# Routing rounds with seven digit steps, ties settled by running counts

### What does this kernel compute?

```python
logits = x @ w_gate                  # 2304 tokens, 8 experts, cap = 288
order = np.argsort(-logits.flatten())
for idx in order:
    tok, e = idx // E, idx % E
    if assigned[tok] >= 0 or counts[e] >= cap:
        continue
    assigned[tok] = e
    counts[e] += 1
...
h = np.maximum(x[mask] @ w1[e], 0.0)    # mask = assigned == e
out[mask] = h @ w2[e]
```

### Which lines change?

Equal keys are no longer kept apart by the token's digits. The rounds have ND = 7 digit steps, six of 32 values and the last of 4. The token's digits, their tables and the ranks of experts go. At the end of a round, bidders above the threshold (`above`) and those exactly at it (`tied`) are formed separately; all of `above` are taken, and of `tied` as many as there is room for, in order of partition and tile: PE adds the tied ones on earlier partitions (matrix `before`), and a running count along the tiles (`tensor_tensor_scan` on DVE) numbers them. The first best expert of a token is found by a running count too (`counted`). Placed tokens are masked through their key (`holding`, `lifted`). The remainder is kept in `y` (bf16), with one update `z = y + digit` for a step in place of `w` and `z`. The set-up has 9 linked instructions in place of 13. `tensor_tensor_scan(out, a, b, 0, mult, add)` computes state = a * state + b from element to element.

```diff
-        KG = 32
         DIGITS = [(27, 31), (22, 31), (17, 31), (12, 31), (7, 31), (2, 31), (0, 3)]
-        LD = len(DIGITS)
-        KS = [KG] * 8 + [16]
-        ND = len(KS)
-        IDMAX = 4095
+        KS = [m + 1 for _, m in DIGITS]
+        ND = len(DIGITS)
+        KG = max(KS)
+        RADIX = float(KG)
...
+        fresh_e = sb("fresh_e", [P, NT, E], BF16)
+        fresh_t = sb("fresh_t", [P, E, NT + 1], BF16)
...
+        lift = sb("lift", [P, NT])
         flip = sb("flip", [P, NT], I32)
...
+        count = sb("count", [P, NT, E])
+        after = at["low"]
+        at["low"] = shared
+        spot = sb("spot", [P, E, NT + 1])
...
+        won = sb("won", [P, 2, E, NT + 1])
+        wonsum = sb("wonsum", [P, 2, E], BF16)
...
-            nc.gpsimd.iota(erank[:, :], pattern=[[-1, E]], base=E, channel_multiplier=0,
-                           allow_small_or_imprecise_dtypes=True).then_inc(s_const, 1)
+            nc.gpsimd.memset(fresh_e[:, :, :], 1.0).then_inc(s_const, 1)
...
-            link(nc.vector.tensor_scalar(flip[:, :], token[:, :], -1.0, float(IDMAX), ALU.mult, ALU.add))
-            link(nc.vector.tensor_scalar(tokbits[:, 0, :], flip[:, :], 9, None, ALU.logical_shift_right))
-            link(nc.vector.tensor_scalar(tokbits[:, 1, :], flip[:, :], 4, 31, ALU.logical_shift_right, ALU.bitwise_and))
-            link(nc.vector.tensor_scalar(tokbits[:, 2, :], flip[:, :], 15, None, ALU.bitwise_and))
-            link(nc.vector.memset(dconst[:, :, :], 1 / KG))
-            link(nc.vector.tensor_scalar(dconst[:, LD - 1:ND, :], tokbits[:, :, :], 1.0, 1 / KG, ALU.add, ALU.mult))
+            link(nc.vector.memset(fresh_e[:, :, 0:1], 0.0))
+            link(nc.vector.memset(fresh_t[:, :, :], 1.0))
+            link(nc.vector.memset(fresh_t[:, :, 0:1], 0.0))
             link(nc.vector.memset(y[:, :], 0.0))
-            link(nc.vector.tensor_copy(digit[:, LD:ND, :], dconst[:, LD:ND, :]))
-            link(nc.vector.memset(free[:, :], 1.0))
+            link(nc.vector.memset(won[:, :, :, :], 0.0))
             link(nc.vector.memset(room[:, :], float(CAP)))
...
-        CHOOSE = 7
-        STEPS = CHOOSE + 2 + LD + 2 + 4 * ND - 2 + 9
+        STEPS = 11 + ND + (3 * ND - 1) + 12
...
+            def keys():
+                return nc.vector.tensor_reduce(out=key[:, :], in_=open_logit[:, :, :], axis=AX, op=ALU.max)
+
+            def holding():
+                return nc.vector.tensor_reduce(out=held[:, :], in_=owner[:, :, :], axis=AX, op=ALU.add)
+
+
+            def lifted():
+                return nc.vector.scalar_tensor_tensor(lift[:, :], held[:, :], -FULL, key[:, :], ALU.mult, ALU.add)
+
             def is_best():
                 return nc.vector.tensor_tensor(best[:, :, :], open_logit[:, :, :],
-                                               key[:, :].unsqueeze(2).to_broadcast([P, NT, E]), ALU.is_equal)
-
-            def ranked():
-                return nc.vector.tensor_tensor(best[:, :, :], best[:, :, :],
-                                               erank[:, :].unsqueeze(1).to_broadcast([P, NT, E]), ALU.mult)
-
-            def first_rank():
-                return nc.vector.tensor_reduce(out=besti[:, :], in_=best[:, :, :], axis=AX, op=ALU.max)
-
-            def is_first():
-                return nc.vector.tensor_tensor(best[:, :, :], best[:, :, :],
-                                               besti[:, :].unsqueeze(2).to_broadcast([P, NT, E]), ALU.is_equal)
+                                               lift[:, :].unsqueeze(2).to_broadcast([P, NT, E]), ALU.is_equal)
+
+
+            def counted():
+                return nc.vector.tensor_tensor_scan(count[:, :, :].rearrange("p t e -> p (t e)"),
+                                                    fresh_e[:, :, :].rearrange("p t e -> p (t e)"),
+                                                    best[:, :, :].rearrange("p t e -> p (t e)"), 0.0, ALU.mult, ALU.add)
 
             def chosen():
-                return nc.vector.tensor_tensor(choice[:, :, :], best[:, :, :],
-                                               free[:, :].unsqueeze(2).to_broadcast([P, NT, E]), ALU.mult)
+                return nc.vector.scalar_tensor_tensor(choice[:, :, :], count[:, :, :], 1.0, best[:, :, :], ALU.is_equal,
+                                                      ALU.mult)
...
+            dve.wait_ge(s_const, 11)
...
                 def cut(j):
-                    dst, a, b, op0, op1 = cuts[j]
-                    return nc.vector.tensor_scalar(dst, flip[:, :], a, b, op0, op1)
-
-                link(opened())
-                link(keys())
-                k_best = do(is_best())
+                    shift, m = DIGITS[j]
+                    return nc.vector.tensor_scalar(digit[:, j, :].bitcast(I32), flip[:, :], shift, m, ALU.logical_shift_right,
+                                                   ALU.bitwise_and)
+
+                k_open = do(opened())
+                k_held = do(holding())
+                after(k_open)
+                k_key = do(keys())
+                after(k_key)
                 k_sign = do(nc.vector.tensor_scalar(flip[:, :], bits, 31, -2 ** 31, ALU.arith_shift_right, ALU.bitwise_or))
-                after(k_best)
-                k_ranked = do(ranked())
+                k_lift = do(lifted())
                 after(k_sign)
                 k_flip = do(nc.vector.tensor_tensor(flip[:, :], bits, flip[:, :], ALU.bitwise_xor))
-                after(k_ranked)
-                k_rank = do(first_rank())
+                after(k_lift)
+                k_best = do(is_best())
                 after(k_flip)
-                do(cut(0))
-                do(cut(1))
-                after(k_rank)
-                k_first = do(is_first())
-                do(cut(2))
-                do(cut(3))
-                after(k_first)
+                for j in range(3):
+                    do(cut(j))
+                after(k_best)
+                k_count = do(counted())
+                for j in range(3, ND):
+                    k_cut = do(cut(j))
+                after(k_count)
                 do(chosen())
-                do(cut(4))
-                do(cut(5))
-                link(cut(6))
-                link(nc.vector.scalar_tensor_tensor(digit[:, 0:LD, :], dbits[:, :, :], 1 / KG, dconst[:, 0:LD, :], ALU.mult,
-                                                    ALU.add))
-
-
-
-                link(nc.vector.tensor_scalar(y[:, 0:NT], digit[:, 0, :], float(KG), None, ALU.mult))
+                after(k_cut)
+                link(nc.vector.tensor_scalar(digit[:, :, :], digit[:, :, :].bitcast(I32), 1 / RADIX, 1 / RADIX, ALU.mult, ALU.add))
+
+
+
+                link(nc.vector.tensor_scalar(y[:, 0:NT], digit[:, 0, :], RADIX, None, ALU.mult))
                 for j in range(ND):
                     k = KS[j]
...
-                    if j > 0:
-                        link(nc.vector.tensor_scalar(w[:, :], z[:, :], found[:, :], None, ALU.subtract))
-                    y_now = w[:, :] if j > 0 else digit[:, 0, :]
                     if j < ND - 1:
-                        link(nc.vector.scalar_tensor_tensor(z[:, :], y_now, float(KG), digit[:, j + 1, :], ALU.mult, ALU.add))
-                    else:
-                        link(nc.vector.tensor_scalar(z[:, :], y_now, float(KG), None, ALU.mult))
+                        link(nc.vector.tensor_tensor(z[:, :], y[:, 0:NT], digit[:, j + 1, :], ALU.add))
                     dve.wait_ge(s_cnt, ph * ND + (j + 1))
...
                     if j < ND - 1:
-                        link(nc.vector.tensor_scalar(y[:, 0:NT], z[:, :], found[:, :], float(KG), ALU.subtract, ALU.mult))
-                link(nc.vector.scalar_tensor_tensor(took[:, :], z[:, :], found[:, :], free[:, :], ALU.is_ge, ALU.mult))
-                link(nc.vector.tensor_tensor(new[:, :, :], choice[:, :, :], took[:, :].unsqueeze(2).to_broadcast([P, NT, E]),
-                                             ALU.mult))
-
+                        link(nc.vector.tensor_scalar(y[:, 0:NT], z[:, :], found[:, :], RADIX, ALU.subtract, ALU.mult))
+                    else:
+                        link(nc.vector.tensor_scalar(z[:, :], y[:, 0:NT], found[:, :], None, ALU.subtract))
+
+
+                past = z[:, :].unsqueeze(2).to_broadcast([P, NT, E])
+                above = won[:, 0, :, 1:NT + 1].rearrange("p e t -> p t e")
+                tied = won[:, 1, :, 1:NT + 1].rearrange("p e t -> p t e")
+                k_above = do(nc.vector.scalar_tensor_tensor(above, past, 0.5, choice[:, :, :], ALU.is_gt, ALU.mult))
+                k_tied = do(nc.vector.scalar_tensor_tensor(tied, past, 0.0, choice[:, :, :], ALU.is_equal, ALU.mult))
+                after(k_tied)
                 with nc.allow_low_precision("counts up to NT"):
-                    nc.vector.tensor_reduce(out=newsum[:, :], in_=new[:, :, :].rearrange("p t e -> p e t"), axis=AX,
-                                            op=ALU.add).then_inc(s_took, 1)
```

(33 more changed lines are left out.)

28 lines of the change are left out of this document (8 added, 20 removed).

### What did one profiled run look like?

The page is one execution under the profiler, slowest core; times in us unless marked ns, Lnnn a source line. Parts: engine busy times, 40 slices in busy tenths (PEclk is TensorE's granted clock), DMA queues, the critical chain, the costliest instruction groups (busy, mean ns, idle before and its releaser), DMA issues.

```text
span 1219.5 us, 22493 instructions
## 1 busy us (share of the span) xinstructions
PE 945.3 (78%) x7705; PEld 878.5 (72%) x7705; DVE 771.3 (63%) x2019; ACT 504.3 (41%) x1108; POOL 125.2 (10%) x129
## 2 busy tenths in 40 slices
PE   5999999972234444309999999999999999999994
PEld 4877777852123333209899998998999989989994
DVE  4555555538876666503874966948849759488483
ACT  3555555520010000003754745737547457375461
POOL 2000000005540000040001010010010100100101
PEclk9999999975555555559999999999999999999998
DMA  7622222204320000044006024042060240420100
GB/s 221 205 66 66 66 66 66 47 10 139 138 69 0 0 0 0 18 169 138 21 18 158 0 70 105 0 118 56 17 158 0 67 108 0 119 56 14 57 1 18
DMA packets 106280, 80.61 MB, mean 66 GB/s; under 512 B 72016, under 2 KB 88400, under 8 KB 105232
## 3 DMA queue, kind: packets, MB, share of 16 engines
q1 hardware_dynamic: 97184, 62.83, 19.6%
q0 software_dynamic: 9072, 17.47, 4.6%
HBM read 70.94 MB, written 9.31 MB: 66 GB/s over the span
## 4 chain that ended last, share of the span: by engine, by line
PE 60%; DVE 21%; issue 9%; ACT 5%; POOL 2%; DMA 2%; DVEq 0%; ACTq 0%; SPq 0%; POOLq 0%
PE pS L1097 9%; PE pS L1099 9%; PE pS L1098 9%; PE pO L864 5%; PE pS L337 4%; DVE ge L807 3%; PE pO L360 3%; PE pO L361 2%; DVE den L1343 2%; PE pT L1097 2%; PE pT L1098 2%; PE pT L1099 2%; DVE g_lo L1334 1%; DVE y L823 1%; PE pT L420 1%
## 5 line engine op out<-in xcount | busy, mean ns | idle before, releaser
L1025 ACT ACTIVATE w_hi<-w_raw 128x512 fp32r<-128x512 f32 x80 | 48.2, 618 | 274.8 <-DMA w_raw<-in_moe_w 274.8
L864 PE MATMUL pO<-ge,choice 128*8 128x32 bf16 (+1 forms) x1071 | 71.3, 233 | 105.5 <-DVE ge L807 105.5
L1097 PE MATMUL pS<-x_hi,win_hi 128*128 128x272 f32 x512 | 149.3, 292 | 4.5 <-DVE num L1347 4.5
L1099 PE MATMUL pS<-x_hi,win_lo 128*128 128x272 f32 x512 | 148.0, 289 | 0.0
L1098 PE MATMUL pS<-x_lo,win_hi 128*128 128x272 f32 x512 | 147.9, 289 | 0.0
L864 PEld LDWEIGHTS pO<-ge,choice 128*8 128x8 bf16 x1071 | 59.1, 102 | 112.6 <-DVE ge L807 112.6
L1097 PEld LDWEIGHTS pS<-x_hi,win_hi 128*128 128x128 f32 x512 | 96.3, 188 | 6.6 <-DVE num L1347 6.3
L1098 PEld LDWEIGHTS pS<-x_lo,win_hi 128*128 128x128 f32 x512 | 96.4, 188 | 0.0
L1099 PEld LDWEIGHTS pS<-x_hi,win_lo 128*128 128x128 f32 x512 | 96.3, 188 | 0.0
L1097 PE MATMUL pT<-g_hi,wout_hi 128*128 128x272 f32 x256 | 76.0, 297 | 25.6 <-DVE g_lo L1334 25.6
L1402 POOL DMA_INDIRECT out<-orow,number x32 | 37.6, 1176 | 478.0 <-DVE orow L1384 470.7
(11 more groups left out here) (222 smaller groups left out, 2750.8 us busy)
## 6 DMA issues: line engine op xcount, KB each, us to landing
w_raw<-in_moe_w SPq DMA_DIRECT2D x64, 512.0 KB, 10.5
xrow<-x_by_expert SPq DMA_DIRECT2D x8, 561.0 KB
qn<-in_q_l SPq DMA_DIRECT2D x32, 128.0 KB, 2.4
kn<-in_k_l SPq DMA_DIRECT2D x32, 128.0 KB, 2.5
vn<-in_v_l SPq DMA_DIRECT2D x16, 256.0 KB, 2.8
stage<-in_moe_w_in SPq DMA_DIRECT2D x1, 4096.0 KB, 13.2
win_hi<-in_moe_w_in POOLq DMA_DIRECT2D x1, 4096.0 KB, 13.8
wout_hi<-in_moe_w_out POOLq DMA_DIRECT2D x1, 4096.0 KB, 16.1
```

What stands on the lines that cost most here:

```text
L864: last = nc.tensor.matmul(pO[0:E, 0:k], choice[:, t, :], ge[:, 0:k, t], start=t == 0, stop=t == NT - 1)
L1025: nc.scalar.activation(piece(w_hi, slot, k % 2), piece(w_raw, slot, k % 2), ACT.Copy).then_inc(s_whi, 1)
L1097: nc.tensor.matmul(dst, hi, x_hi, start=start, stop=False)
L1099: return nc.tensor.matmul(dst, lo, x_hi, start=False, stop=stop)
```

### How long did it take before?

| what | value |
|---|---|
| median of 3 runs | 1221.31 us (1220.72 to 1223.32) |
| the profiled execution's own time | 1221.35 us |
| its span, first to last instruction | 1219.5 us |
| attention, to the first round | 0 to 272 us |
| routing, first round to the slots | 272 to 514 us |
| rows to DRAM and back | 514 to 552 us |
| experts and wide layer | 552 to 1219 us |
| busy of the span: PE, DVE, ACT, POOL | 78%, 63%, 41%, 10% |
| matmuls of the counting, line 864 | 1071 (7 rounds x 9 steps x 17) |

### What happened to the run time?

Change in run time: -2.7%.

| | before | after |
|---|---|---|
| median of the runs | 1222.21 us (4 runs, 1220.72 to 1223.32) | 1188.81 us (4 runs, 1187.16 to 1190.39) |
| ratio | | 0.9727, 95% interval 0.9709 to 0.9746 |
| profiled execution, span | 1219.5 us | 1186.7 us |
| the first opening begins | 272.5 us | 271.6 us |
| seven rounds | 236.6 us | 204.9 us |

A forecast was written before the change was run, and what follows sets the result against it. A chain of hand-overs between DVE and PE, not a full engine, was taken to bound the routing. From 1221.35 us, seven rounds took off 32.6 and the set-up 1.1, giving 1187.7 us; range 1183.5 to 1194.5 us.

The forecast's parts named there:

- Two steps fewer: Digit steps of each round: 8 steps of 32 values become 6, at 2.64 us each, -5.28 us a round.
- One update for two: Remainder update in each step: saves nothing, since it ends inside PE's counting with 0.71 us of DVE idle time as cover.
- The last step: Last digit step of a round, 4 values for 16: 1.45 us in place of 1.75, -0.30 a round.
- The opening: Start of a round, up to the first comparison: 2.87 us in place of 3.17, -0.30 a round.
- The end: From the last step to the next opening: 3.75 us with the new tie settling, +1.23 a round.
- The scans: Running counts on DVE in opening and end: taken as 0.39 us for 136 elements, 0.42 with gap for 144.
- POOL's delay unchanged: POOL's stretches of subtractions beside the rounds: no change in the delay to DVE, 2.5 us either way.
- The set-up: Kernel start: nine short instructions for 13 let DVE's first attention copy start at 8.83 us or so, -1.1 us.
- The update on the path: Rival, digit steps: each of six steps loses 0.26 us more, 10.9 in all, 1176.8 us; 4 in 100.
- the loss behind the routing: Rival, after the routing: saved steps return as a wait for some hidden transfer, time near 1221 us; 2 in 100.
- the slow scan: Rival, running counts: 0.08 us per element makes seven rounds 151 us longer, 1339 us; 3 in 100.
- POOL meeting the end of a round: Rival: POOL's third stretch falls on the serial round end, near 10 us delay in place of 5, 1192.7 us; 7 in 100.

The follow-up runs named there:

- the kernel with short pieces: Changed kernel with POOL's subtractions for the wide layer's weights in pieces of 512 columns in place of 2048: 1186.34 us, ratio 0.9676.
- the heavier filler: Unread matmuls in nearly all PE idle time of the rounds, added to the changed kernel with POOL's subtractions moved to DVE: 1153.16 us, ratio 0.9439.

### Why was the prediction right?

The measured 1188.81 us lie 1.1 us above the forecast, and the mechanism is the one forecast: the gain is the two steps. That the sum comes so close is in part luck, for its small errors cancel.

- **Two steps fewer, 5.28 us a round.** Right and shown twice: the step is 2.64 us in both traces, and the kernel before with seven steps has the ratio of the whole change.
- **One update for two, nothing.** Right where POOL is idle (24.14 against 24.13 us). Beside POOL I had left it out: with the update put back, one execution was some 2 us longer there, which is within the 2.5 us that I had put down for POOL either way and no more than other kernels differ by.
- **The last step, 1.45 us.** It was 1.57. The mis-sized term is PE's 0.50 us: 17 matmuls of 4 columns took 0.60. In the trace single matmuls of 32, 16 and 4 columns start 60, 32 and 27 ns apart, and the last of a run takes 0.24, 0.20 and 0.17 us; halving the columns from 32 to 16 halves the first of these times, going on to 4 hardly changes it.
- **The opening, 2.87 us.** It was 2.81: the scaling of the digits with one input takes 0.21 in place of 0.28 us.
- **The end, 3.75 us.** It was 3.89. The sum over 272 elements took 0.44, less than my 0.53, and from its end to the limit went 0.46, less than my 0.59; but the scan took 0.46 in place of 0.39, and `above`, `tied` and `k_new` 0.38 to 0.39 in place of 0.30, the bound I had named for the first two and not carried to the third. The updates of `owner` took 0.37 to 0.38 where the one before took 0.22. All four work on tiles with a stride; `chosen`, the same kind of instruction on as many elements without one, took 0.29.
- **The scans.** 0.43 us for 136 and 0.457 for 144 elements. The rule of the Trainium skill ("DVE: opcode table, instruction layouts, handler registers and perf-mode slots", section "Datapath and trigger behaviour") had given 0.44 and 0.46; the trace agrees with it and not with the row that I took.
- **A round, 4.65 us less.** It was 28.58 - 24.13 = 4.45, seven of them 31.2 us where I had 32.6. The errors above add up to that: 0.12 in the last step, 0.14 in the end, -0.06 in the opening and 0.02 in the six steps.
- **POOL's delay unchanged.** 36.8 and 36.3 us. The total held, but the walk through the stretches was off in its parts: they cost 16.6, 15.8 and 3.9 us where I had 15, 15 to 16 and 6, errors that cancel. The other kernels with POOL's subtractions in place had 34 to 40 us with hardly different code, so part of this agreement is luck.
- **The set-up, -1.1 us.** The first copy came at 9.11 in place of 9.91 us, 0.8 us earlier; the first round began 1.0 us earlier. The fills end at 9.08, later than the 8.72 that I had worked out: they began at 7.51 in place of 7.37, and the one of 288 elements took 0.30 us. (All nine instructions are fills, not eight.) Whether it carries through the attention can't be told from single executions: three of the other kernels began their rounds 1.7 to 2 us later than their like.
- **The rivals.** The update on the path is excluded by putting it back, the loss behind the routing by the first row, 32.6 us earlier, and a span that is shorter by as much (32.8 us), the slow scan by its row. POOL meeting the end of a round didn't happen in the change itself: its third stretch ended at 352.01 us, and the end of its round began at 352.18, so it was missed by little. It does happen in the kernel with short pieces, and costs what I had said, about one piece an instruction.

### What carries over to other kernels?

In a loop of hand-overs between two engines, count the hand-overs and not the instructions: a step was worth its full 2.64 us, while an instruction under the other engine's cover was worth nothing where no third engine disturbed. The cover is itself the resource to look for: a second engine's work that blocks the chain through a common port belongs into the idle time of the engine that it would block, as 36 us of delay here became nothing. Idle time can be spent only once, though: with the counting shortened as well, the pieces were no longer covered, and the two gains hardly added. And before a slow engine's clock is blamed, look at the layout of what it reads.

### What did the runs show of the hardware that I had not expected?

- PE's matmuls of 32 bf16 columns at a stride of 36 bytes start 60 ns apart in a run of 17, at 1.2 and at 2.4 GHz alike; with the columns side by side they start 27 ns apart at 1.2 GHz, and the 17 take 0.69 in place of 1.18 us. No run has them side by side at 2.4 GHz. The Trainium skill ("SBUF — State Buffer", section "Door 1: The DMA port swizzle") names a penalty where accesses cross a line of 16 bytes each time; the runs here fit that for PE's moving operand, though only at the one stride, and none tells such a penalty from another cost of the stride.
- With 4 columns the 17 matmuls took 0.60 us (27 ns apart) in the old layout and 0.57 (25 ns apart) side by side, hardly less than the 0.69 of 32 columns side by side.
- PE busy for 34.05 of 50 us left the granted clock at 0.50. With the heavier filler it rose to 1.00 for 3.4 to 6.8 us at a time and fell back: PE was busy for 17.01 of the 17.10 us before one rise, and for 4.58 of the 6.80 us before the fall that followed it. No run separates what made it fall.
- With the columns side by side the inner operand of DVE's comparison is one repeated value, and its two instructions took 0.83 us in place of 0.53; the two changes came together.
